# Attention, gated layer and experts on one core: split fp32r products throughout, expert weights split once, token lists kept on chip

### What is the reference?

```python
def _attn_ref(q, k, v, M_prev, z_prev, beta):
    scores = scale * np.matmul(q, k.transpose(0, 1, 3, 2))
    scores = np.where(causal, -1000000000.0, scores)
    a = np.exp(scores - scores.max(-1, keepdims=True))
    a /= a.sum(-1, keepdims=True) + 1e-09
    local = np.matmul(a, v)
    q_p = phi(q)                     # phi(x) = where(x > 0, x, exp(x) - 1) + 1
    mem_ret = np.einsum('bhsd,bhde->bhse', q_p, M_prev)
    mem_norm = np.einsum('bhsd,bhd->bhs', q_p, z_prev)[..., None] + 1e-06
    g = 1.0 / (1.0 + np.exp(-beta))[None, :, None, None]
    return g * mem_ret / mem_norm + (1 - g) * local

def _moe_ref(x, w_gate, w_val, w_out, rms_g):
    xn = x / np.sqrt(np.mean(x * x, axis=-1, keepdims=True) + 1e-06) * rms_g
    g = xn @ w_gate
    return (g * (1.0 / (1.0 + np.exp(-g)))) * (xn @ w_val) @ w_out

def _moe2_ref(x, w_gate, w_output_gate, w1, w2):
    logits = x @ w_gate
    e_idx = np.argmax(logits, axis=1)
    gate_w = softmax(logits)[np.arange(N), e_idx]
    eom = 1.0 / (1.0 + np.exp(-(x @ w_output_gate)))
    for e in range(E):
        mask = e_idx == e
        ye = np.maximum(x[mask] @ w1[e], 0.0) @ w2[e]
        out[mask] = gate_w[mask, None] * eom[mask, e, None] * ye
```

### What does the change do?

Attention takes split fp32r operands: queries and keys come transposed from the host, are split on ScalarE and VectorE or GpSimd, and DMAs within the chip's memory stack high and low parts on the 128 rows, so that a score tile is two products over 128 rows (query high and low against key high twice, then against key low). The probabilities are split after their transpose: ScalarE writes the high part, VectorE the low one. The value matmuls are 208 columns wide (130 in the last tile of a head), high and low columns of the values beside each other, and VectorE adds the two halves when it gathers the output from PSUM; in each step it does this ahead of the row maximum. The first tile of the gated layer is normalised, turned and partly multiplied at the end of the attention program. Token lists are made by matmuls and stay on chip. An expert's weights are split once for all its slots, into two buffers of both parts; the second product of a slot comes after the first product of the next. Cut to its core:

```diff
+def gated_products(pe, sh, b, c, part=None):
+    KD, FC = H * D // P, 512
+    xH, xL = sh["xH"], sh["xL"]
+    gvH, gvL = (sh[n][:, :].rearrange("p (m k f) -> p m k f", m=2, k=KD) for n in ("gvH", "gvL"))
+    gate, value = (sh["scores"][:, (2 * m + b) * FC:(2 * m + b + 1) * FC] for m in range(2))
+    cols = slice(c * FC, (c + 1) * FC)
+    for k in part or range(KD):
+        first, end = k == 0, k == KD - 1
+        for w, start, stop in ((gvH, first, False), (gvL, False, False)):
+            pe.matmul(gate, xH[:, k, :], w[:, 0, k, cols], start=start, stop=stop)
+            pe.matmul(value, xH[:, k, :], w[:, 1, k, cols], start=start, stop=stop)
+        pe.matmul(gate, xL[:, k, :], gvH[:, 0, k, cols], start=False, stop=end)
+        mm = pe.matmul(value, xL[:, k, :], gvH[:, 1, k, cols], start=False, stop=end)
+    return mm
...
+            def stack_qk(n):
+                sp.wait_ge(qk_split, n + 1)
+                if n >= 2:
+                    sp.wait_ge(sc_done, 2 * NT * (n - 1))
+                for a in range(2):
+                    head = slice(a * D, (a + 1) * D)
+                    for dst, first, second in ((q_st, qH, qL), (kH_st, kH, kH), (kL_st, kL, kL)):
+                        to = dst[n % 2][a]
+                        sp.dma_start(to[0:D, 0:S].bitcast(F32), first[head, :].bitcast(F32)
+                                     ).then_inc(qk_stacked[a], 16)
+                        sp.dma_start(to[D:P, 0:S].bitcast(F32), second[head, :].bitcast(F32)
+                                     ).then_inc(qk_stacked[a], 16)
...
+            def split_qk(n):
+                if n == 0:
+                    pool.wait_ge(qk_split, 1)
+                    return
+                pool.wait_ge(qk_high, 2 * n + 1)
+                pool.tensor_tensor(qL[:, :], q_raw[:, :], qH[:, :].bitcast(F32), ALU.subtract).then_inc(split_chain, 1)
+                pool.wait_ge(qk_high, 2 * n + 2)
+                pool.tensor_tensor(kL[:, :], k_raw[:, :], kH[:, :].bitcast(F32), ALU.subtract).then_inc(qk_split, 1)
...
+            def score_tile(g):
+                h, i = g // NT, g % NT
+                n, a = h // 2, h % 2
+                bank = SCORE_BANKS[a][i] * 512
+                if i == 0:
+                    pe.wait_ge(qk_stacked[a], 16 * QK_STACKS * (n + 1))
+                if g >= 3:
+                    pe.wait_ge(exp_done, g - 2)
+                qT = q_st[n % 2][a][:, P * i:P * i + P]
+                high, low = kH_st[n % 2][a], kL_st[n % 2][a]
+                if i < FULL:
+                    cols = P * (i + 1)
+                    out = scores[:, bank:bank + cols]
+                    pe.matmul(out, qT, high[:, 0:cols], start=True, stop=False)
+                    pe.matmul(out, qT, low[:, 0:cols], start=False, stop=True)
+                    pe.matmul(scores[:, bank + P * i:bank + P * i + P], ident_bf[:, :], causal_bf[:, :],
+                              start=False, stop=True, skip_group_check=True).then_inc(sc_done, 1)
                 else:
+                    for half in range(2):
+                        out = scores[:, bank + 512 * half:bank + 512 * half + HALF_S]
+                        part = slice(half * HALF_S, (half + 1) * HALF_S)
+                        pe.matmul(out, qT, high[:, part], start=True, stop=False)
+                        pe.matmul(out, qT, low[:, part], start=False, stop=True)
+                    diag = bank + 512 + HALF_S - TAIL
+                    pe.matmul(scores[:, diag:diag + TAIL], ident_bf[:, :], causal_bf[:, 0:TAIL],
+                              start=False, stop=True, skip_group_check=True).then_inc(sc_done, 1)
...
+            def value_product(g):
+                h, i = g // NT, g % NT
+                n, a = h // 2, h % 2
+                rows = P if i < FULL else TAIL
+                out = heads_out[g % 2]
+                if a == 0 and i == 0:
+                    pe.wait_ge(v_split, n + 1)
+                    pe.wait_ge(phi_stacked, 16 * PHI_STACKS * (n + 1))
+                if g >= 2:
+                    pe.wait_ge(o_ready, g - 1)
+                pe.matmul(out[0:rows, MEM_AT + SHIFT[a]:MEM_AT + SHIFT[a] + 2 * DV],
+                          phi_st[n % 2][a][:, P * i:P * i + rows],
+                          mz_hl[n % 2][:, a, :, :].rearrange("p t c -> p (t c)"),
+                          start=True, stop=True, skip_group_check=True)
+                pe.wait_ge(low_done, g + 1)
+                first, wide = (0, WIDE) if i < FULL else (SHIFT[a], 2 * DV)
+                to = out[0:rows, first:first + wide]
                 for j in range(i + 1):
+                    part = slice(j * rows, (j + 1) * rows)
+                    values = v_hl[n % 2][:, j, :, :, :].rearrange("p a t c -> p (a t c)")
+                    values = values[:, FROM[a] + first:FROM[a] + first + wide]
+                    pe.matmul(to, pTH[g % 2][:, part], values, start=False, stop=False, skip_group_check=True)
+                    last = pe.matmul(to, pTL[g % 2][:, part], values, start=False, stop=(j == i), skip_group_check=True)
                 last.then_inc(pv_done, 1)
...
+            def high_probs(g):
+                i = g % NT
+                w = P * (i + 1) if i < FULL else TAIL * NT
+                act.wait_ge(tp_done, g + 1)
+                if g >= 2:
+                    act.wait_ge(pv_done, g - 1)
+                act.activation(pTH[g % 2][:, 0:w], turned[g % 2][:, 0:w], ACT.Copy).then_inc(high_done, 1)
...
+            def low_probs(g):
+                i = g % NT
+                w = P * (i + 1) if i < FULL else TAIL * NT
+                dve.wait_ge(high_done, g + 1)
+                if g >= 2:
+                    dve.wait_ge(pv_done, g - 1)
+                dve.tensor_tensor(pTL[g % 2][:, 0:w], turned[g % 2][:, 0:w], pTH[g % 2][:, 0:w].bitcast(F32),
+                                  ALU.subtract).then_inc(low_done, 1)
...
+            def gather_out(g):
+                h, i = g // NT, g % NT
+                rows = P if i < FULL else TAIL
+                dve.wait_ge(pv_done, g + 1)
+                if i == 0 and h >= 2:
+                    dve.wait_ge(parts_done, 2 * (h - 1))
+                dve.tensor_reduce(o_sb[h % 2][0:rows, i, :].rearrange("p (m c) -> p m c", m=2),
+                                  heads_out[g % 2][0:rows, SHIFT[h % 2]:SHIFT[h % 2] + 2 * MEM_AT].rearrange(
+                                      "p (m x) -> p m x", m=2)[:, :, 0:2 * DV].rearrange("p m (t c) -> p m c t", t=2),
+                                  AX.X, ALU.add).then_inc(o_ready, 1)
...
+            for g in range(STEPS + 8):
+                if 0 <= g - 5 < STEPS:
+                    gather_out(g - 5)
+                if g < STEPS:
+                    row_max(g)
+                if 0 <= g - 3 < STEPS:
+                    low_probs(g - 3)
+                if g == STEPS + 2:
+                    low_tile()
+                if g >= 10 and g % NT < 3:
+                    (denominators, inverses, coefficients)[g % NT](g // NT - 2)
+                if g % (2 * NT) == 4 and g // (2 * NT) + 1 < PAIRS:
+                    phi_sum(g // (2 * NT) + 1)
+                if g == 2 * NT * LAST + 4:
+                    normalise()
...
             def products(t, c, par):
                 m = 3 * t + c
-                b = (par + c) % 2
                 if c == 0:
-                    pe.wait_ge(turn_free, 1 if is_tile(t, 0) else turn_no(t - 1, X_NEXT) + 1)
+                    pe.wait_ge(turn_free, turn_no(t - 1, X_NEXT) + 1)
                 when_apart(pe, hid_ready, m - 1, pe_passed)
-                cols = slice(c * FC, (c + 1) * FC)
-                for k in range(KD):
-                    first, end = k == 0, k == KD - 1
-                    for w, start, stop in ((gvH, first, False), (gvL, False, False)):
-                        pe.matmul(pg[b][:, :], xH[:, k, :], w[:, 0, k, cols], start=start, stop=stop)
-                        pe.matmul(pv[b][:, :], xH[:, k, :], w[:, 1, k, cols], start=start, stop=stop)
-                    pe.matmul(pg[b][:, :], xL[:, k, :], gvH[:, 0, k, cols], start=False, stop=end)
-                    mm = pe.matmul(pv[b][:, :], xL[:, k, :], gvH[:, 1, k, cols], start=False, stop=end)
-                mm.then_inc(gv_done, 1)
+                rest = range(KD // 2, KD) if is_tile(t, 0) and c == 1 else None
+                gated_products(pe, sh, (par + c) % 2, c, rest).then_inc(gv_done, 1)
...
+            def list_tokens(t):
+                pe.wait_ge(ids_ready, t + 1)
+                pe.wait_ge(place_read, t + 1)
+                pe.matmul(pr[:, 0:BLOCKS], ids_bf[:, 0, :], block_bf[:, :], start=True, stop=False)
+                pe.matmul(pr[:, 0:BLOCKS], ids_bf[:, 1, :], block_bf[:, :], start=False, stop=True).then_inc(listed, 1)
...
+            def list_ids(t):
+                n = 4 * t
                 dve.wait_ge(posf_ready, t + 1)
+                when(dve, listed, t)
```

(196 more changed lines are left out.)

1313 lines of the change are left out of this document (648 added, 665 removed).

### What does the profiler show before the change?

The page is one execution under the profiler, slowest core; times in us unless marked ns, Lnnn a source line. Parts: engine busy times, 40 slices in busy tenths (PEclk is TensorE's granted clock), DMA queues, the critical chain, the costliest instruction groups (busy, mean ns, idle before and its releaser), DMA issues. The chain is left out here.

```text
span 1766.9 us, 23559 instructions
## 1 busy us (share of the span) xinstructions
PE 1576.8 (89%) x6532; PEld 1146.2 (65%) x6532; DVE 795.0 (45%) x1458; ACT 572.0 (32%) x1176; POOL 445.6 (25%) x451
## 2 busy tenths in 40 slices
PE   6999999999999999799999999999377767777775
PEld 4666666666666666688888888888255555555554
DVE  1222222222222222333243333333488898888886
ACT  3233333333333322311111121211255555554553
POOL 1111111111111111100000000000256555665563
PEclk9999999999999999999999999999699999999999
DMA  3111111111111110200000000001311233330300
GB/s 68 28 40 40 40 39 39 39 39 39 39 39 39 39 32 7 93 13 19 19 24 12 24 12 24 12 18 60 130 58 57 93 103 127 124 123 24 114 28 0
DMA packets 100339, 84.86 MB, mean 48 GB/s; under 512 B 67818, under 2 KB 77330, under 8 KB 100310
## 3 DMA queue, kind: packets, MB, share of 16 engines
q1 hardware_dynamic: 95702, 72.98, 13.8%
q0 software_dynamic: 4608, 11.51, 2.4%
HBM read 70.07 MB, written 16.23 MB: 49 GB/s over the span
## 5 line engine op out<-in xcount | busy, mean ns | idle before, releaser
L496 DVE TENSOR_REDUCE neg_max<-scores 128x1 f32<-128x128 f32 (+4 forms) x160 | 86.9, 543 | 490.6 <-PE scores L338 490.6
L1460 DVE TENSOR_TENSOR wL<-w_sb,wH 128x512 fp32r<-128x512 f32 x250 | 284.8, 1170 | 26.5 <-ACT wH L1341 23.1
L334 PE MATMUL scores<-qkpT 64*128 64x512 f32 (+5 forms) x384 | 253.0, 778 | 0.7 <-ACT qkpT L422 0.7
L371 PE MATMUL heads_out<-v_aug,probsT 128*128 128x65 f32 (+2 forms) x960 | 219.7, 396 | 0.0
L1230 POOL TENSOR_TENSOR wL<-w_sb,wH 128x512 fp32r<-128x512 f32 x150 | 209.4, 1422 | 37.1 <-ACT wH L1341 36.7
L371 PEld LDWEIGHTS heads_out<-v_aug,probsT 128*128 128x128 f32 (+2 forms) x960 | 185.7, 290 | 22.9
L1341 ACT ACTIVATE wH<-w_sb 128x512 fp32r x300 | 166.4, 619 | 37.1 <-issue 22.0
L432 ACT ACTIVATE probs<-scores,neg_max 128x128 f32<-128x128 f32 (+4 forms) x160 | 91.0, 568 | 253.4 <-DVE neg_max L496 250.7
L1280 PE MATMUL ph<-wH,cxH 128*128 128x512 f32 x200 | 86.1, 431 | 74.8 <-DVE wL L1460 70.6
L930 DVE TENSOR_TENSOR gs<-pg,sig 128x512 f32<-128x512 f32 x54 | 37.4, 692 | 244.4 <-ACT sig L868 244.4
L1280 PE MATMUL pyc<-wH,hH 128*128 128x512 f32 x200 | 92.2, 461 | 55.8 <-DVE hL L1476 55.8
(11 more groups left out here) (178 smaller groups left out, 2947.4 us busy)
## 6 DMA issues: line engine op xcount, KB each, us to landing
w_sb<-w SPq DMA_DIRECT2D x64, 512.0 KB, 4.3
stage<-gv_chunks SPq DMA_DIRECT2D x13, 512.0 KB, 3.6
y_mid<-yr SPq DMA_DIRECT2D x18, 264.0 KB, 2.1
x_tile<-x_mid SPq DMA_DIRECT2D x18, 256.0 KB, 2.6
q_raw<-q SPq DMA_DIRECT2D x32, 128.0 KB, 2.2
k_raw<-k SPq DMA_DIRECT2D x32, 128.0 KB, 2.3
v_aug<-v SPq DMA_DIRECT2D x32, 128.0 KB, 2.3
x_mid<-x_sb SPq DMA_DIRECT2D x16, 256.0 KB, 2.3
```

Of the source, the lines that this page charges most:

```text
L334: pe.matmul(scores[0:rows, bank + c:bank + c + w], qT, qkpT[par][part, 1, c:c + w], start=True, stop=True)
L371: last = pe.matmul(out[0:rows, DV:2 * DV], probsT[s % 2][0:kr, j * rows:(j + 1) * rows], v_aug[par][0:kr, j, a, :], start=False, stop=(j = ...
L496: dve.tensor_reduce(neg_max[0:rows, s % 4:s % 4 + 1], scores[0:rows, bank:bank + cols], AX.X, ALU.max, negate=True).then_inc(max_done, 1)
L1460: dve.tensor_tensor(wL[:, half, i, :], raw(slot, half, i), wH[:, half, i, :].bitcast(F32), ALU.subtract).then_inc(w_low_dve, 1)
```

### How long did it take before?

| | before |
|---|---|
| time, median of 3 runs | 1768.74 us (1767.92 to 1773.65) |
| span of the profiled execution | 1766.9 us |
| TensorE matmul busy | 1576.8 us (89%), 6532 instructions |
| VectorE busy | 795.0 us (45%) |
| ScalarE busy | 572.0 us (32%) |
| GpSimd busy | 445.6 us (25%) |
| DMA | 84.86 MB, mean 48 GB/s |

### What was predicted before the run?

TensorE was to bind the experts and nearly balance with VectorE and ScalarE in attention. Attention 372 + gated layer 500 + seam 25 + experts 322 + tail 10 = 1229, plus a little for waits: 1245 us, range 1180 to 1330.

### Faster or slower?

| | before | after |
|---|---|---|
| time, median | 1769.39 us (1767.92 to 1773.65, 4 runs) | 1145.07 us (1142.4 to 1147.2, 4 runs) |
| span of the profiled execution | 1766.9 us | 1145.5 us |
| start of attention's last value product | 718.5 us | 295.9 us |
| start of the gated layer's last output product | 1241.2 us | 802.6 us |
| start of the last expert product | 1758.3 us | 1137.0 us |

Of the 621 us that the span lost, attention gave 423, the gated layer 16 (522.7 to 506.7) and all that follows 183 (525.7 to 342.9): 11 of them in the seam before the experts (30.3 to 19.2 us from the last output product to the first expert product), the rest in the expert slots.

The account below looks back on a forecast made before the run.

Parts of the forecast that it names:

- Gated layer, 500 us forecast: Gated layer: the 134 matmuls of a tile stay, 27.6 us a tile, 18 tiles, 496 us, given as 500.
- 25 + 322 + 10 us forecast: After the gated layer: seam before the experts 25 us, 25 expert slots bound by TensorE 322 us, tail 10 us.
- the gaps allowed for: Expert slot: 60 matmuls at 0.21 us make 12.4 us, raised to 12.9 us with gaps.
- The added 16 us for new waits: Whole kernel: a little added for new waits to the sum of 1229 us, giving 1245 us.
- Attention, 372 us forecast: Attention: 160 steps at 2.2 us, 352 us, and 20 us to start, against about 710 before.
- 2.2 us a step: Attention step: TensorE's estimated 2.0 us for about 13 instructions, plus some waiting between balanced engines.
- The balance of engines: Attention step: TensorE 2.0, VectorE 1.7 and ScalarE about 1.5 us, so balanced that they wait some.
- The strongest other way: Eight-link attention step nearly unoverlapped, 5.2 us or 830 us in all; expert slots stay 19.4; about 1,850 us; slower 0.02.
- the 4.4 us of the old step: Attention before: 159 matmuls per pair of heads, 44 us a pair, 4.4 us a step; float32 products in two instructions.

### Why was the prediction right in direction and mechanism, and too high?

**The main cause of the outcome is attention, 423 of the 621 us that the span lost** (its last product starts at 295.9 us instead of 718.5). TensorE sets its pace before (busy for all of 350 us) and is the engine nearest to setting it after (busy 255 of 273 us). Its steps, one tile of query rows of one head each, became shorter, from 4.32 to 1.71 us; two things stand out.

- *The format.* Before, each score, memory and value product was a float32 matmul in two instructions. With only these products made single fp32r in the kernel before, their low parts left out, the time fell by 276 us (1770.47 to 1494.34) and a step to 2.62 us. The 0.91 us from there to 1.71 are what the clock and the new layout gave together.
- *The clock.* The kernel before ran its whole attention at the lower of TensorE's two levels (1.2 GHz), and the kernel after runs it, from 24.7 us on and but for some 3 us, at the upper (2.4 GHz). The column of the granted clock hides it: it reads 1.00 through the attention before and 0.99 after. The records tell it.

The kernel before, TensorE's timeline where attention ends and the gated layer begins (start us, us):

```profile
711.15 1.06 PE L349 MATMUL turned<-ident,probs 128*128 128x128 f32 x4
...
733.22 0.63 PE L780 MATMUL pv<-gvH,xH 128*128 128x512 f32 x1
733.64 0.63 PE L779 MATMUL pg<-gvL,xH 128*128 128x512 f32 x1
734.07 0.47 PE L780 MATMUL pv<-gvL,xH 128*128 128x512 f32 x1
734.38 0.39 PE L781 MATMUL pg<-gvH,xL 128*128 128x512 f32 x1
734.61 0.39 PE L782 MATMUL pv<-gvH,xL 128*128 128x512 f32 x1
```

The granted clock is given as 1.00 for 700 to 730, for 730 to 735 and for 780 to 1000 us; but equal products stand 0.43 us apart until 734.07 us and 0.23 us after. From 700 to 730 us TensorE had been idle for a third of the time. The kernel after, at the start of its attention:

```profile
24.45 0.40 PE L441 MATMUL heads_out<-v_hl,pTH 128*128 128x208 f32 x1
24.68 0.27 PE L442 MATMUL heads_out<-v_hl,pTL 128*128 128x208 f32 x1
24.80 0.27 PE L441 MATMUL heads_out<-v_hl,pTH 128*128 128x208 f32 x1
24.90 0.28 PE L442 MATMUL heads_out<-v_hl,pTL 128*128 128x208 f32 x1
25.02 0.49 PE L416 MATMUL turned<-ident,probs 128*128 128x128 f32 x3
```

The product goes from 0.40 to 0.27 us in place. Four of the unchanged float32 transposes took 1.06 us in the attention before, and three take 0.49 here. With all value products narrowed to 130 columns, the kernel after had a granted clock of 0.50 from about 42 to 55 us in its profile, and three of these transposes took 0.86 us there: the pace of the attention before, now with a column that says so. The small bf16 matmul of the causal mask, unchanged, tells the level of the whole stage (min/median/max ns, first and last start us; before, then after):

```profile
L338 PE MATMUL scores<-causal_bf,ident_bf x160: 257/289/290, 19.9 to 708.6; 128*128 128x128 bf16 x128, 64*64 64x64 bf16 x32
L397 PE MATMUL scores<-causal_bf,ident_bf x124: 229/230/330, 24.1 to 288.2; 128*128 128x128 bf16 x124
```

It took 289 ns before (257 in the smaller last tile) and takes 230 after. The Trainium skill, "TensorE: Matmul & The Clock Gate", section "Single matmul latency", gives (219 + N)/1.2 ns for the lower level and (398 + N)/2.4 for the upper, which for N = 128 are 289 and 219 ns: the first agrees with the trace, the second is 5% under its 230.

The kernel after itself was at a granted clock of 0.50 from 76 to 79 us. Just before, TensorE had waited 1.85 us for the low part of the probabilities, which came late because ScalarE had waited 3.02 us for a load of keys:

```profile
72.42 0.69 ACT L475 ACTIVATE k_raw<-k_raw 128x576 f32<-128x576 f32 x1 [3.02 <-DMA k_raw<-k_pairs]
73.94 0.42 ACT L523 ACTIVATE pTH<-turned 128x320 fp32r<-128x320 f32 x1
74.40 0.49 DVE L637 TENSOR_TENSOR pTL<-turned,pTH 128x320 fp32r<-128x320 f32 x1 [2.35 <-ACT pTH L523]
74.94 0.28 PE L441 MATMUL heads_out<-v_hl,pTH 128*64 128x130 f32 x1 [1.85 <-DVE pTL L637]
```

What the clock is worth can be estimated from the longer dip, that of the narrowed kernel: 2.36 us a step at the lower level (one head) against 1.71, times 160 steps, about 104 us of attention's 423. What is left beside it and the format, 423 - 276 - 104 = 43 us, would be the new layout's. No run held the clock low throughout, so both stay estimates; why one kernel reached the upper level and the other did not is open.

**The second part is the experts, 172 us.** The high and low parts of the weights are made once per expert instead of in every slot, and a slot fell from 19.4 to 12.24 us, with TensorE busy 297.7 of 299 us at a granted clock of 1.00, where it was busy 118 of 160 us at 0.94. With VectorE's split made three times the kernel took 145.9 us longer, VectorE was busy 176 of 180 us and TensorE waited for it again. That confirms the mechanism. In the rows, from 834 us to 4 us before the last expert product, VectorE was busy 379 us of 443 where it had been busy 130 of 299: 249 us more, of which 105 fell into time in which it had been idle and 144 made the stage longer.

TensorE's rows after, at the upper level, behind score products of 256 and of 512 columns (L396):

```profile
68.73 0.27 PE L396 MATMUL scores<-kL_st,q_st 128*128 128x256 f32 x1
68.85 0.23 PE L397 MATMUL scores<-causal_bf,ident_bf 128*128 128x128 bf16 x1
...
72.56 0.40 PE L396 MATMUL scores<-kL_st,q_st 128*128 128x512 f32 x1
72.80 0.23 PE L397 MATMUL scores<-causal_bf,ident_bf 128*128 128x128 bf16 x1
```

Point by point:

- *Gated layer, 500 us forecast:* 506.7 measured. Right.
- *Seam (from the last output product to the first expert product), experts and tail, 25 + 322 + 10 us forecast:* 342.9 measured. The pace was TensorE's, as said; the slot is 12.24 us where 12.9 was forecast, because the gaps allowed for are not there. The added 16 us for new waits were not needed either.
- *Attention, 372 us forecast:* 295.9 measured. **This is the step that failed: "2.2 us a step".** It was made of TensorE's 2.0 us, from 13 instructions at 0.21 us with a reduction by eye for narrower ones, and 0.2 us of waiting because VectorE's 1.7 and ScalarE's 1.5 us lie close. The instruction count was right (13.2), the price was not: 0.12 us each, 1.6 us a step. The 0.21 us came from products of 512 columns. In the rows above the next matmul starts 0.24 us behind a product of 512 columns and 0.12 behind one of 256; value products of 208 and of 130 columns stand equally about 0.11 us apart, so between these two the width does not set the price, and in a head's last tile, with 64 query rows, they stand 0.06 us apart. Visible waiting added 0.11 us, not 0.2. Together (2.2 - 1.71) x 160 = 78 of the 100 us by which the forecast was too high: the mechanism held, the price was mis-sized.
- *The balance of engines:* VectorE's sum was close, 245.6/160 = 1.54 us a step, but it has slack: without the coefficients of all but two heads it did 22 us less in 150, and the time stayed at 1145.09 us. Four more matmuls a step cost 33.5 us, half of what they occupy at 0.108 us each. So TensorE is the engine nearest to the limit. The waiting that the forecast put down to the engines' balance has a more exact reason in the trace: 15.5 of TensorE's 18 idle us are waits for the low part of the probabilities, and the longest of them stand behind ScalarE's wait for the next keys (14 waits, 24.6 us in all), as in the four rows from 72.42 us on. A load that is issued earlier was not tried.
- *The order of VectorE's step:* with the gather behind the row maximum and the low part the time was 1150.62 us, 5.5 more. Gathering first is worth 0.5%.
- *The strongest other way,* an unoverlapped chain of 5.2 us a step: did not happen; a step takes 1.71 us and an expert slot 12.24.
- *A wrong reading that did no harm:* the forecast took the 4.4 us of the old step for float32 at two instructions alone. Had the price been carried over from the old attention instead of from the gated layer, it would have been a price at the lower clock.

### What carries over to other kernels?

Price a matmul by the spacing of records with the same shape and at the same clock level, and read that level off an instruction that does not change (a transpose, a mask), because the column of the granted clock can read 1.00 over a stretch at the lower level. Two engines that are both busy nine tenths are told apart by taking work from one: if the time does not move, that work had slack. Preparation of weights belongs to the weight, not to its use, as soon as the engine that prepares is the one that others wait for.

### What did the runs show of the hardware that was not expected?

- The clock: some 700 us of back-to-back TensorE work in float32 stayed at the lower level, and so did the same attention with single fp32r products (busy 149.83 of 150 us, transposes 427 ns); the gated layer's fp32r products began at the lower level too and stand at the upper spacing from 734.07 us on.
- Small VectorE operations with two operands on chip can wait for GpSimd. In the kernel after (min/median/max ns, first and last start us):

```profile
L653 DVE TENSOR_TENSOR den<-o_sb,eps x32: 150/492/1476, 33.5 to 296.6; 128x10 f32<-128x10 f32 x32
L658 DVE RECIPROCAL rden<-den x32: 196/198/219, 34.8 to 296.9; 128x10 f32<-128x10 f32 x32
L664 DVE TENSOR_TENSOR coef<-rden,gates x32: 157/398/1270, 38.5 to 297.1; 128x10 f32<-128x10 f32 x32
```

The reciprocal, with one operand, always takes 0.2 us; the other two, of the same size, take up to ten times their least. In the timeline (start us, us) a long one ends when the GpSimd operation beside it ends, 101.46 against 101.43 us:

```profile
100.00 1.43 POOL L332 TENSOR_TENSOR phiL<-phi_e,phiH 128x576 fp32r<-128x576 f32 x1
100.24 1.22 DVE L664 TENSOR_TENSOR coef<-rden,gates 128x10 f32<-128x10 f32 x1
```

The Trainium skill, "SBUF — State Buffer", section "SBUF: two separate sides", states that a VectorE operation with two inputs in SBUF, the on-chip memory, and a GpSimd operation that reads SBUF lock each other out for a whole instruction; these rows agree. It cost nothing that could be measured: with these small operations left out for 30 of the 32 heads the time stayed at 1145.09 us.
